# Routing inside the SoLU tiles, an earlier root for the first tile, and one pass of 384 tokens for experts with a third tile

### What was edited?

- *Memory.* `x2_rows`, in token order, becomes `x2_sorted`: 24 tiles of 128 places, by expert, each row 512 values of x, the token's number and its weight. Since places may stay empty, SP fills all 24 tiles during attention with a row of zeros and a number past the last token (two tiles per head).
- *Routing in the slots.* The block `route` is gone. For each tile VectorE picks the expert at the end of the next slot (`pick_expert`), ScalarE takes the exponentials of the logits (`gate_exps`) behind the copy of the result, TensorE counts places in two small matmuls (`positions`) one third into the projection up, and VectorE writes number and weight (`weight_rows`) and finds the place (`place_rows`) two slots later, behind the low part (in the last slots in front of it). POOL sends the tile's rows to their places with a scatter (`send`); SP's stores of x are gone. The gate of tile i-1 is made in the middle of tile i's projection down.
- *Root.* ScalarE loads the table of the root and takes it right behind the first exponentials; the cut of tile 2 goes ahead of them, and its low part ahead of POOL's last `normalise`.
- *Experts.* SP loads x and `info` of a tile with plain loads, the first four ahead of all weights, the others behind the pieces 5, 6 and 7 of the weights of their expert. An expert with a third tile projects three tiles up in one pass (`up_triple`): 96 matmuls of 384 columns, one chunk of 128 features per bank. The third tile is turned in the expert before, between its first and second projection down. `h_full`, `h_hi` and `h_lo` replace the separate counters of pair and extra tile.

```diff
@@ class SoluStart, up
+            if n == 1 and positions is not None:
+                positions(i - 4)
@@ attention, SP
+            sp.wait_ge(empty_set, 2)
             for h in range(HEADS):
...
+                for i in range(EMPTY * h, min(EMPTY * (h + 1), SLOT_TILES)):
+                    sp.dma_start(x2_dram[P * i:P * (i + 1), :], empty_row[:, :]).then_inc(filled, 16)
+            sp.wait_ge(filled, 16 * SLOT_TILES)
@@ attention, POOL
             cut_v(0)
+            Gp.memset(empty_row[:, :], 0.0).then_inc(empty_set, 1)
+            pool.wait_ge(empty_set, 1)
+            Gp.iota(empty_row[:, DM:DM + 1].bitcast(I32), pattern=[[0, 1]], base=NO_TOKEN,
+                    channel_multiplier=0).then_inc(empty_set, 1)
             scale_q(2)
...
+            start.cut_x_low(pool, 2, 0)
             normalise(HEADS - 1)
-            start.cut_x_low(pool, 2, 0)
@@ attention, ScalarE
+                if g == G:
+                    start.cut_x_high(act, 2, 0)
             act.wait_ge(dense_step, dense_steps(PIECES))
             start.exps(act, 0, 0, first_e)
+            nc.scalar.activation(exp_table[:, 2:3], mask_scale[32:64, 0:1], ACT.Sqrt)
+            start.square_root(act, 0)
             for i in range(2):
                 x_out(HEADS // 2 - 1, i)
-            start.cut_x_high(act, 2, 0)
-            start.square_root(act, 0)
@@ solu_block, POOL
+            def send(i):
+                s = i % 2
+                pool.wait_ge(x2_out, i + 1)
+                pool.wait_ge(weight_step, 2 * (i + 1))
+                pool.wait_ge(place_step, PLACE * (i + 1))
+                Gp.indirect_dma_start(x2_dram, bass.IndirectOffsetOnAxis(ap=place[s][:, 0:1].bitcast(U32), axis=0),
+                                      x2[s][:, :], None, bounds_check=PLACES - 1,
+                                      oob_is_err=False).then_inc(stored[s], 16)
...
+            for i in range(NT):
                 if i >= 3:
                     start.cut_x_low(pool, i, i % 2)
+                if i >= 5:
+                    send(i - 5)
+                if i < PW:
...
+            for i in range(NT - 5, NT):
+                send(i)
@@ solu_block, ScalarE
+            def gate_exps(i):
+                act.wait_ge(neg_done, i + 1)
+                if not below(i, 1):
+                    act.wait_ge(weight_step, 2 * i)
+                nc.scalar.activation(ex[:, :], lg, ACT.Exp, bias=neg_lg[:, 0:1],
+                                     accum_out=total[:, 0:1]).then_inc(ex_done, 1)
...
+                nc.scalar.activation(x2[s][:, 0:DM], x2_ps[:, :], ACT.Copy).then_inc(x2_out, 1)
+                if not below(i, 1):
+                    gate_exps(i - 1)
@@ solu_block, VectorE
+            def pick_expert(i):
+                dve.wait_ge(lg_full, i + 1)
+                V.tensor_reduce(top[:, :], lg, AX.X, ALU.max).then_inc(pick, 1)
...
+                V.tensor_scalar(hot16[:, :], ranked[:, :], best[:, 0:1], None, ALU.is_equal).then_inc(hot_done, 1)
+                V.tensor_scalar(neg_lg[:, :], top[:, :], -1.0, None, ALU.mult).then_inc(neg_done, 1)
+                V.tensor_scalar(base[:, :], best[:, :], float(-CT * P), float(E * CT * P), ALU.mult, ALU.add)
+
+            def weight_rows(i, s, n):
...
+                V.tensor_copy(x2[s][:, DM:DM + 1].bitcast(I32), number[:, bass.ts(i, 1)])
+                dve.wait_ge(ex_done, i + 1)
+                V.tensor_scalar(total[:, :], total[:, :], 1e-9, None, ALU.add).then_inc(weight_step, 1)
+                dve.wait_ge(weight_step, 2 * i + 1)
+                V.reciprocal(x2[s][:, DM + 1:DM + 2], total[:, :]).then_inc(weight_step, 1)
+
+            def place_rows(i, s):
+                k = PLACE * i
+                dve.wait_ge(pos_full, i + 1)
+                V.tensor_tensor(mine[:, :], last_pos_ps if below(i, NT) and i == NT - 1 else pos_ps, hot16[:, :], ALU.mult).then_inc(pos_read, 1)
+                V.tensor_tensor(before16[:, :], before16[:, :], hot16[:, :], ALU.add)
+                dve.wait_ge(pos_read, i + 1)
+                V.tensor_reduce(pos[:, :], mine[:, :], AX.X, ALU.add).then_inc(place_step, 1)
+                dve.wait_ge(place_step, k + 1)
+                V.tensor_scalar(over[:, :], pos[:, :], float(cap), float(PLACES), ALU.is_ge, ALU.mult).then_inc(place_step, 1)
+                dve.wait_ge(place_step, k + 2)
+                V.scalar_tensor_tensor(place[s][:, :], pos[:, :], base[:, 0:1], over[:, :], ALU.add,
+                                       ALU.add).then_inc(place_step, 1)
...
                 V.tensor_tensor(lnt_lo[:, :, :], lnt_ps[:, :, :].rearrange("p a (c t) -> p (a c) t", c=4),
                                 lnt_hi[:, :, :], ALU.subtract).then_inc(lnt_lo_done, 1)
-                if not below(i, 2):
-                    logits_out(i - 2)
+                if exists(i + 2) and not below(i, 2):
+                    weight_rows(i - 2, s, n - 1)
+                    place_rows(i - 2, s)
...
                 if exists(i + 2):
                     start.top(dve, i + 2, s)
+                if not below(i, 1):
+                    pick_expert(i - 1)
@@ solu_block, TensorE
                 for c in range(FC):
+                    if c == FC // 2 and not below(i, 1):
+                        gate(i - 1)
...
+            def positions(i):
...
+                pe.wait_ge(hot_done, i + 1)
...
+                    pe.wait_ge(ex_done, i + 1)
...
+                ins = mm(out, tri16[:, :], hot16[:, :], start=True, stop=False)
+                ins = mm(out, ones16[:, :], before16[:, :], start=False, stop=True)
@@ experts, SP
+            for g in range(XB):
+                load_x(g)
+            for g in range(XB):
+                load_info(g)
             for e in range(1, E):
                 for j in range(PW):
...
+                    g = CT * e + j - (PW - CT)
+                    if j >= PW - CT and g >= XB:
+                        load_x(g)
+                        load_info(g)
@@ experts, TensorE
+            def up_triple(e):
+                up_ready(e, 3)
+                for f in range(FC):
+                    if f >= BANKS:
+                        pe.wait_ge(h_lo, FC * e + f - BANKS + 1)
...
+                    chunk(e, f, h_ps[f % BANKS][:, 0:TRIPLE], 3).then_inc(h_full, 1)
...
+                    up_triple(e)
                 with pe.Else():
-                    pass_over(pe, xt_full)
-                up_pair(e)
+                    up_pair(e)
...
-                with holds(pe, bits, g + 2):
-                    up_extra(e)
-                with pe.Else():
-                    pass_over(pe, extra_full, EXTRA)
                 down(g)
+                if e + 1 < E:
+                    third_x(g + CT + 2)
```

More of the change, by code:

```diff
@@ L858, in _ @@
             sp.wait_ge(zeroed, 1)
-            sp.dma_start(x2_dram[NT * P:NT * P + 1, :], zeros[0:1, :]).then_inc(zeros_stored, 16)
             for t in range(NT):
-                sp.dma_start(a["out"][t * P:(t + 1) * P, :], zeros[:, :]).then_inc(zeros_stored, 16)
-            for i in range(PW - RAW):
-                store(i, i % 2)
-                load(i + RAW)
-            with sp.Fori((PW - RAW) // 2, NT // 2) as n:
-                for s in range(2):
-                    store(2 * n + s, s)
@@ L868, in _ @@
-            for s in range(2):
-                sp.wait_ge(stored[s], 16 * (NT // 2))
-            sp.wait_ge(zeros_stored, 16 * (NT + 1))
+                sp.dma_start(a["out"][t * P:(t + 1) * P, :], zeros[:, 0:DM]).then_inc(zeros_stored, 16)
+            for j in range(RAW, PW):
+                load(j)
+            sp.wait_ge(zeros_stored, 16 * NT)
         @block.gpsimd
         def _(pool):
-            nc.gpsimd.memset(zeros[:, :], 0.0).then_inc(zeroed, 1)
-            for i in range(PW):
+            Gp = nc.gpsimd
@@ L887, in _ @@
+            for i in range(NT - 5, NT):
+                send(i)
+            for s in range(2):
+                pool.wait_ge(stored[s], 16 * (NT // 2))
         @block.scalar
@@ L948, in down @@
                 pe.wait_ge(lnt_lo_done, i + 1)
-                if not (isinstance(i, int) and i == 0):
+                if not below(i, 1):
                     pe.wait_ge(x2_out, i)
@@ L1167, in experts @@
-def experts(nc, a, info, mask, x2_dram, weights, raw, xs, x_in, y, consts, const_at, tiles_per_expert):
+            positions(NT - 1)
+def experts(nc, a, info, mask, x2_dram, weights, raw, spare, x_in, y, consts, const_at, tiles_per_expert):
     E, DM, FF = a["w1"].shape
@@ L1338, in _ @@
                     x_high(g + CT + 1)
-                with holds(act, bits, g + 2):
-                    for b in range(EXTRA):
-                        extra_high(e, b)
-                with act.Else():
-                    pass_over(act, extra_hi, EXTRA)
                 cut_hi(e + 1, 4)
@@ L1431, in up_pair, with chunk, up_ready @@
-            def up_pair(e):
-                pe.wait_ge(xs_lo_done, CT * e + 2)
+            def chunk(e, f, out, n_tiles):
+                n = 0
```

(8 more changed lines are left out.)

492 lines of the change are left out of this document (212 added, 280 removed).

### Where does the old version spend its time?

How to read it: one execution, slowest core, us unless ns; L and a number is a source line. 1 busy time by engine, 2 the same in 40 slices (tenths; PEclk the granted TensorE clock), 3 DMA queues, 4 the chain that set the end, 5 groups by cost and what they waited for, 6 DMA issues and landing times. The chain is left out here.

```text
span 706.3 us, 12871 instructions
## 1 busy us (share of the span) xinstructions
PE 635.6 (90%) x4596; PEld 571.8 (81%) x4596; DVE 426.8 (60%) x786; ACT 402.8 (57%) x767; POOL 294.4 (42%) x277
## 2 busy tenths in 40 slices
PE   2999999999999999699999998617998999999993
PEld 1999999999999998588888887516897988887982
DVE  4688888888888885376565464153564426545620
ACT  3588888888988886444645543203544335544520
POOL 4357676568787864295320100011223041241221
PEclk9999999999999999899999999756999999999998
DMA  5666555655546410181200000027666155666210
GB/s 147 158 166 165 137 147 125 159 146 126 143 117 162 117 43 1 31 313 45 78 26 15 31 16 15 30 76 263 206 207 212 63 195 195 235 209 210 99 36 12
DMA packets 37381, 86.11 MB, mean 122 GB/s; under 512 B 6720, under 2 KB 8896, under 8 KB 37315
## 3 DMA queue, kind: packets, MB, share of 16 engines
q1 hardware_dynamic: 33474, 75.78, 37.0%
q0 software_dynamic: 3840, 9.45, 3.8%
HBM read 53.74 MB, written 12.58 MB: 94 GB/s over the span
## 5 line engine op out<-in xcount | busy, mean ns | idle before, releaser
L567 DVE TENSOR_TENSOR p_lo<-lnt_ps,p_hi 128x384 f16<-128x384 f32 x192 | 104.9, 549 | 25.1 <-ACT p_hi L435 25.1
L435 ACT ACTIVATE p_hi<-lnt_ps 128x384 f16<-128x384 f32 x192 | 91.5, 488 | 37.5 <-PE lnt_ps L686 36.9
L562 DVE TENSOR_REDUCE neg_max<-h_ps 128x1 f32<-128x768 f32 x96 | 91.6, 954 | 25.1 <-PE h_ps L675 24.6
L686 PE MATMUL lnt_ps<-consts,p_exp 128*128 128x128 f32 x576 | 94.1, 279 | 2.6 <-DVE p_lo L567 2.4
L675 PE MATMUL h_ps<-KK,QQ 128*128 128x384 f32 x384 | 92.7, 364 | 3.9 <-DMA KK<-mask_rows 3.9
L1273 POOL DMA_INDIRECT out<-x_t,info x24 | 24.3, 1011 | 160.3 <-ACT x_t L1282 124.5
L698 PE MATMUL one_ps<-v_cut,p_hi 128*128 128x192 bf16 x576 | 90.0, 246 | 0.7 <-ACT pv_sb L435 0.7
L459 ACT ACTIVATE p_exp<-h_ps,neg_max 128x768 f32<-128x768 f32 x96 | 86.7, 903 | 5.6 <-DVE neg_max L562 5.6
L699 PE MATMUL one_ps<-v_cut,p_lo 128*128 128x128 bf16 x576 | 87.4, 219 | 0.0
L686 PEld LDWEIGHTS lnt_ps<-consts,p_exp 128*128 128x128 f32 x576 | 70.5, 145 | 11.9 <-issue 6.1
L675 PEld LDWEIGHTS h_ps<-KK,QQ 128*128 128x128 f32 x384 | 64.0, 194 | 4.1 <-issue 4.1
(11 more groups left out here) (226 smaller groups left out, 1691.0 us busy)
## 6 DMA issues: line engine op xcount, KB each, us to landing
w_raw<-in_w SPq DMA_DIRECT2D x40, 512.0 KB, 4.1
x_t<-in_w SPq DMA_DIRECT2D x24, 512.0 KB, 3.7
QQ<-qk_hi SPq DMA_DIRECT2D x32, 192.0 KB, 3.2
KK<-qk_hi SPq DMA_DIRECT2D x32, 192.0 KB, 3.7
qk<-in_qT SPq DMA_DIRECT2D x16, 192.0 KB, 3.7
qk<-in_kT SPq DMA_DIRECT2D x16, 192.0 KB, 4.0
v_raw<-in_v SPq DMA_DIRECT2D x16, 192.0 KB, 2.7
QQ<-qk_lo SPq DMA_DIRECT2D x16, 192.0 KB, 4.2
```

The source lines that it names most:

```text
L435: return nc.scalar.activation(out, in_, ACT.Copy, **kw)
L562: V.tensor_reduce(neg_max[:, g % PB:g % PB + 1], both(s_ps[g % 2]), AX.XY, ALU.max, negate=True).then_inc(max_done, 1)
L567: V.tensor_tensor(p_lo[g % PB][:, TH * i:TH * (i + 1), :], t_ps[i][:, 0:HALF].rearrange("p (k q) -> p k q", q=P), p_hi[g % PB][:, TH * i:T ...
L686: ins = nc.tensor.transpose(t_ps[i][:, P * k:P * (k + 1)], p_exp[g % PX][:, P * kt:P * (kt + 1)], ident)
```

### How long did it take before?

| what | us |
|---|---|
| median of 3 runs | 706.84 (705.65 to 707.66) |
| the profiled execution | 708.04 |
| its span, first to last instruction | 706.3 |
| TensorE busy | 635.6 (90%) |
| VectorE busy | 426.8 (60%) |
| ScalarE busy | 402.8 (57%) |
| POOL busy | 294.4 (42%) |

### What was expected?

TensorE was taken as the bound in attention, SoLU slots and experts, with an idle stretch before the experts. Terms sum to -20.8 from the profiled 708.04, giving 687.2; less 1.2 against the median, 686.0 us; range 679 to 694.

### Did it help?

Run time went down by 3.3%.

The changed kernel took **683.96 us** (median of 4 runs, 681.68 to 686.0); the kernel before, beside it, 707.11 (705.65 to 707.66). The ratio is 0.9674, 95% interval 0.9645 to 0.9703. Unchanged and beside other experiments it later gave 685.35 (0.9692, 0.9669 to 0.9715). The profiled execution took 683.91 us, its span is 682.1; before, 708.04 and 706.3.

What follows compares the result with a forecast made beforehand.

Steps and rivals of the forecast that it cites:

- Root, -4.2: End of attention: first tile's root taken at about 288.0 instead of 292.26, so TensorE's turns follow earlier; -4.2 us.
- Fills, 0: Attention: 24 stores of empty rows, 6.3 MB, fit in SP's pauses and cost 0; outer bound 20.6 us.
- SoLU, +5.0: Nine SoLU slots: routing adds 1.8 us on TensorE plus waits for ScalarE and VectorE; +5.0 us, bounds +1.8 to +9.
- Last two slots, +0.45: End of SoLU: gate leaves the slot's end, but a table load and place come ahead of the cuts; +0.45 us, within +-1.5.
- The hole, -13.15: From ScalarE's last copy to the first expert matmul: 29.95 us becomes 16.8; -13.15 us, bounds -10.5 and -15.
- Gather, -2.4: Experts: TensorE's 2.42 us wait for the gather of expert 2's third tile goes, as SP loads x earlier; -2.4 us.
- One pass, -5.5: Expert 2's projection up: two passes of 22.3 us become one of 16.6 to 17.0; -5.5 us, bounds -0.5 and -6.0.
- Drains, -1.0: Experts: two drains fewer per expert on TensorE; -1.0 us, bounds 0 to -2.
- The light ring: SoLU rival: VectorE's small steps run beside POOL's wait, TensorE's lag stays under 2.3 us; +1.8, 683 us, chance 0.14.
- The heavy one: SoLU rival: send and weight cuts collide with VectorE in every slot that has them; +9, 690 us, chance 0.18.
- x behind the weights: Expert rival: x of expert 1's second tile, queued behind weights, stalls TensorE about 6 us; 692 us, chance 0.12.
- The fills as a stall: Attention rival: stores delay QQ and KK, TensorE waits 1.7 us in 12 heads, 20.6 us; 707 or more, chance 0.03.

### Why was the prediction right, point by point?

The kernel is faster, 683.96 (or 685.35) against a forecast of 686.0, and the terms come out as the table has them. Part of the closeness of the sum is luck: the hole was 2.0 us longer than forecast, and in this pair of profiles the last two slots were 2.0 us shorter than forecast, by a clock that other profiles did not get. In the second profile of after the last two slots are near their forecast (+0.7) and the hole is 2.9 us too long; there the start of SoLU, 1.3 us earlier than forecast, the first slot's 1.5 us and the 2.0 us at the end of the program make up for it, and the last two of these were not in the sum.

**Root, -4.2.** -4.12 (-3.5 to -5.8 over all profiles), and the run with it undone lost it again. Not counted in the sum were some 1.3 us: the wait before the projection had also cost the clock. The row was there to be read, the first pass of the projection at the low level.

**Fills, 0.** Shown by doubling them, and by the two starts of SoLU with and without them, 294.25 and 294.37.

**SoLU, +5.0.** +4.87, and mostly for the reasons given: 0.15 us per slot on TensorE for the positions (forecast 0.2), and three slots of 14.3 to 14.7, where the ring with POOL's cuts was put at 14.65. Two things differ. TensorE stopped not at the gate but at the positions, for the gate's exponential; in the slot checked the turned copy was ready at 356.28 and the gate began at 356.33. The run with the positions moved shows that the place of the stop is of no use: it then stops at the gate. And the ring is 13.36 us in plain slots (forecast 13.65; ScalarE's high cuts start at 376.78 and 390.14), which costs nothing beside a TensorE slot of 13.42.

By the rule of the Trainium skill (SBUF — State Buffer, "Who interferes with whom"), that a VectorE instruction with two SBUF inputs contends with a GpSimd one that reads SBUF, the prediction expected more steps to be caught. The traces agree: 1.53 to 1.89 us for the root step where it had been 1.24 in the earlier trace rows (0.22 when nothing is beside it), 0.35 instead of 0.15 for the count, and place in the run with the cuts ahead, while the row with one operand in PSUM kept its time. The price was not the +9 that I had attached to it, as each step is caught only for what is left of POOL's instruction.

**Last two slots, +0.45.** -1.59 in this pair of profiles is luck: the same code took 24.4 to 26.8 us in its other profiles, and the code of before 24.7 and, in the run with the root alone, 20.5. At a granted clock of 1.00 the two slots of before took 10.5 and 10.0 us there; of the new code no profile has both at 1.00, but the first alone took 11.3 and the second alone 11.6. So at equal clock, pieced together from several profiles, the change costs 2.4 us here, and not 0.45: before, the waits for the copy of the logits were 5.1 us; after, those for the positions, lnt_lo and the turned copy are 5.4 (second profile), and TensorE is busy 2.0 us longer, 1.1 of it with the gate of tile 10, which now stands ahead of the last copy. The prediction had priced none of these waits.

**The hole, -13.15.** The step that failed is its sum, 16.8 us, which measured 18.76 here and 18.8 to 19.7 in other runs. Up to the end of the last place it was 6.3 (6.7 forecast). Then POOL's issue began 0.86 us behind the end of place instead of 0.3; from the issue to the next block's x load 4.76 (4.6 to 5.3 in other runs), where landing and switch had 3.15; x landed in 3.4, not 2.7, but in 2.7 to 3.4 in other runs. From the turn to the first matmul 3.38, near the 3.6. So the term that was too small is the path of the scatter, by 2.2 us. The scatter as a whole is worth 4.1 to 4.8 us, by the run without it.

**Gather, -2.4.** -2.79, and the load held back again brought a wait of 3.55.

**One pass, -5.5.** -5.02 for all of expert 2, the pass 16.9 us of TensorE (16.6 to 17.0 forecast); +5.5 when undone.

**Drains, -1.0.** Nothing in experts 3 to 6, so the term was mis-sized: a drain fewer in TensorE's list gave nothing there. In the last expert 0.8 us fewer lie between its start and its first scatter. Behind the last scatter 2.0 us are gone in every profile of the new order (4.6 against 6.6); that was not forecast and its cause is open.

**Rivals.** The light ring would have been +1.8: it fails at the three long slots. The heavy one fails too, at +4.9 for the slots against +9. x behind the weights fails: no wait of TensorE for x stands in expert 0. The fills as a stall fail by their doubling.

### What carries over to other kernels?

Price a step that moves off the bounding engine by the ring it joins, and look which POOL instruction runs beside it: the order of POOL's scatter and cuts was worth 2.9 us in the slots here and costs nothing. A chain of small steps that can be made tile by tile leaves only its last link in the hole; that link is a scatter, a landing and a load, so read each from a row of its own kind (4.1 to 4.8 us for the scatter, 2.7 to 3.4 for the load) and not from the fastest one. Where a wait is taken out of or put before TensorE's work, add the clock of the work behind it, some 1.3 to 1.8 us here. Before small steps are moved out of a wait's way, look whether what is waited for begins late because of them: lnt_lo did not, and the move only gave ScalarE's turned copy a later start.

### What did the runs show of the hardware?

A wait of TensorE cost more than itself where it could be put in and taken out. With 4.46 us of wait before the first turns the next slot ran partly at the lower level and took 1.3 to 1.4 us more; a held-back load, 3.55 us of wait, cost 5.3, with a granted clock of 0.79 behind it.

In the last two SoLU slots the same code with nearly the same waits got different clocks: the second of them took 11.6 us at 1.00, 13.1 at 0.87 and 14.1 to 14.2 at 0.76. What decided between them isn't shown. This alone makes 23.2 to 26.8 us of the two slots, so a single pair of profiles can't price a change of 2 us there.

VectorE's small steps with two SBUF operands end with POOL's instruction beside them, whether that is a subtraction of two arrays (1.53 us instead of 0.22, ending within 0.02 us of it) or a plain copy (0.68 us, also within 0.02). A step beside the same kind of subtraction with one of its operands in PSUM kept its 0.15 us.
